# Attention of batches 2 to 4 placed beside the MLPs, MLPs in two phases over 384 and 768 tokens, scores of two heads side by side

## The diff under test

The kernel is written anew as one list of pieces of work (`order`), which every engine walks from its first entry to its last. The pieces are, for a pair of heads: q and k transposed (Q), v split (V), scores (S), exponentials (E), the division by the row sums (N), probabilities transposed (T) and multiplied with v (PV0, PV1); and for a block of tokens: the RMS norm and split (R, X), gate and value products (G, U), down products (D, DL). The first batch's attention stands alone at the front. The MLPs then take four blocks, of 384, 384, 768 and 768 tokens, both MLPs of a block one after the other. The second batch's attention is spread over the first block's MLPs, the third and fourth batch's over the second block's. Each MLP of a block has two phases: first all gate and value products, with the hidden values kept in SBUF, then all down products. So weights are loaded and split 96 times instead of 144, and the lo parts of the weights move from DVE to POOL. The gate uses a tanh in place of the sigmoid. The two heads of a pair sit in rows 0 to 63 and 64 to 127 of one tile, and their score matmuls are issued alternately, each over 64 rows; the two 64-row tails are put into one 128-row tile. The loops are gone: the instruction streams are straight.

```diff
-    T = 384
-    BLOCKS = TOKENS // T
+    BLOCK_HALVES = (1, 1, 2, 2)
+    STAGE1 = 2
+    MLPS = 2
+    LAST_F = 2
...
+    def phase_order(ph):
+        t, m = phases[ph]
+        for j in range(FT):
+            for h in range(halves(ph)):
+                yield "G", ph, j, h
+                yield "U", ph, j, h
...
+        for f in range(FT - LAST_F):
+            yield "D", ph, f, 0
...
+        for a in range(accs(ph)):
+            yield "DL", ph, a, 0
...
+    done_by = {0: 2 * BATCH_PAIRS, 1: 4 * BATCH_PAIRS}
+    for t in range(len(BLOCK_HALVES)):
+        mlp = [x for m in range(MLPS) for x in phase_order(t * MLPS + m)]
+        now = []
+        if t in done_by:
+            end = rest.index(("PV1", done_by[t] - 1, 1, 0)) + 1
+            now, rest = rest[:end], rest[end:]
+        cut = mlp.index(("D", t * MLPS + 1, 1, 0))
...
+        for x in mlp:
+            order.append(x)
+            cm += mlp_cost(*x)
+            while now and ca * total_m <= cm * total_a:
+                ca += att_cost(*now[0])
+                order.append(now.pop(0))
...
+    S_RINGS = ((4, 5), (0, 1))
+    R_RING, R_RING_FIRST = (6, 7), (6, 7, 2, 3)
...
+        GV_RING, WO_RING, U_RING = 2, 3, 3
...
+            def gv_lo(n):
+                pool.wait_ge(gv_hi_done, n + 1)
+                flat = "p a t f -> p (a t f)"
+                nc.gpsimd.tensor_tensor(gv_sp[n % GV_RING][:, LO, :, :, :].rearrange(flat), raw_gv[n % 2][:, :, :, :].rearrange(flat),
+                                        gv_sp[n % GV_RING][:, HI, :, :, :].rearrange(flat).bitcast(FP32), ALU.subtract
+                                        ).then_inc(gv_lo_done, 1)
...
+            def gv_hi(n):
+                act.wait_ge(raw_gv_loaded[n % 2], (n // 2 + 1) * 32)
+                if n >= GV_RING:
+                    ph, j = divmod(n - GV_RING, FT)
+                    act.wait_ge(val_ready, q0[ph] + (j + 1) * halves(ph))
...
+                elif kind == "S":
...
+                    if b < FULL:
+                        w, qs = width(b), slice(b * P, (b + 1) * P)
+                        for wq, wk in PASSES:
+                            for hh in range(2):
+                                part = slice(hh * D, hh * D + D)
+                                nc.tensor.matmul(psum[:, s_banks[n][hh], 0:w], q_t[par][part, wq, qs], k_t[par][part, wk, 0:w],
+                                                 start=(wq, wk) == PASSES[0], stop=False)
...
+                elif kind in ("G", "U"):
+                    n, g = a * FT + b, kind == "U"
...
+                    if kind == "G":
+                        pe.wait_ge(gv_lo_done, n + 1)
+                    if turn(a, b, c) >= ring:
+                        pe.wait_ge(u_done, q0[a] + turn(a, b, c) - ring + 1)
+                    else:
+                        bank_free(a, bank, pe)
+                    for kt in range(KT):
+                        if b == 0 and kind == "G":
+                            pe.wait_ge(xs_done, rows0[a] + c * KT + kt + 1)
+                        for w, x in PASSES:
+                            mm = nc.tensor.matmul(psum[:, bank, 0:W], w_sp[:, w, int(g), kt, :], x_sp[:, x, kt, c * W:(c + 1) * W],
...
```

More of the change, by code:

```diff
@@ L30, in attention_moe_program @@
     PAIRS = HEADS // 2
+    BATCH_PAIRS = H // 2
     TOKENS = B * S
@@ L41, in attention_moe_program @@
     FT = DF // P
-    T = 384
-    BLOCKS = TOKENS // T
-    STEP = 4
+    UNITS = PAIRS * TILES
+    SLOTS = 3
     LAG = 2
[L46 to L54, removed]
-    def width(i):
-        return min(P * (i + 1), S)
@@ L60, in rows @@
-    def rows(i):
-        return min(P, S - P * i)
+    Q0 = 2 * P
+    Q1 = S - Q0
+    PT_LEN = TILES * Q1
+    PT_C0, PT_C1 = FULL * Q1, (FULL - 1) * Q1
+    PB = TILES * P
+    P_LEN = PB + FULL * P
+    W = 384
+    BLOCK_HALVES = (1, 1, 2, 2)
+    BLOCK_FIRST = (0, 1, 2, 4)
+    STAGE1 = 2
+    MLPS = 2
+    LAST_F = 2
+    XCOLS = 3 * S
+    assert TAIL == 64 and D == 64 and FULL == 4 and TOKENS == 6 * W and KT == 4 and B == 4
+    HI, LO = 0, 1
+    PASSES = ((HI, HI), (HI, LO), (LO, HI))
@@ new lines, in width, with unit, attention_order @@
+    def width(i):
+        return P * (i + 1)
+    def unit(p, i):
+        return p * TILES + i
+    def attention_order():
+        for u in range(3):
+            yield "Q", 0, u, 0
+        yield "V", 0, 0, 0
+        for n in range(UNITS + LAG):
+            p, i = divmod(n, TILES)
+            p2, i2 = divmod(n - LAG, TILES)
+            if n < UNITS:
+                yield "S", p, i, 0
+            if n >= LAG:
+                yield "T", p2, i2, 0
+            if 1 <= n <= UNITS:
+                yield ("N",) + divmod(n - 1, TILES) + (0,)
+            if n >= LAG:
+                yield "T", p2, i2, 1
+            if n < UNITS:
+                yield "E", p, i, 0
+            if n >= LAG and i2 == 1:
+                yield "PV0", p2, 0, 0
+            if n >= LAG and i2 == FULL:
+                yield "PV1", p2, 0, 0
+                yield "PV1", p2, 1, 0
+                if p2 + 1 < PAIRS:
+                    yield "V", p2 + 1, 0, 0
+            if n < UNITS and p + 1 < PAIRS and 1 <= i <= 3:
+                yield "Q", p + 1, i - 1, 0
@@ new lines, in att_cost, with halves, accs @@
+    def att_cost(kind, p, i, x):
+        if kind == "T":
+            return (330 if x == 0 else 220) if i == FULL else (i + 1) * 109
+        if kind == "S":
+            return 930 if i == FULL else (460, 490, 650, 810)[i]
+        return {"Q": 436, "PV0": 916, "PV1": 860}.get(kind, 10)
+    phases = [(t, m) for t in range(len(BLOCK_HALVES)) for m in range(MLPS)]
+    PHASES = len(phases)
+    def halves(ph):
+        return BLOCK_HALVES[phases[ph][0]]
+    def accs(ph):
+        return (KT if phases[ph][1] == 0 else W // P) * halves(ph)
@@ new lines, in prep_order @@
+    def prep_order(t):
+        for h in range(BLOCK_HALVES[t]):
+            yield "R", t, h, 0
+        for h in range(BLOCK_HALVES[t]):
+            for c in range(KT + 1):
+                yield "X", t, h, c
+    def phase_order(ph):
[4 more added lines that the diff above has]
+                yield "U", ph, j, h
+        prep = list(prep_order(t + 1)) if m == 1 and t + 1 < len(BLOCK_HALVES) else []
+        for f in range(FT - LAST_F):
+            yield "D", ph, f, 0
+            for _ in range(halves(ph) + 1 if f > 0 else 0):
+                if prep:
+                    yield prep.pop(0)
+        for a in range(accs(ph)):
+            yield "DL", ph, a, 0
+            if prep:
+                yield prep.pop(0)
+        for x in prep:
+            yield x
@@ new lines, in mlp_cost @@
+    def mlp_cost(kind, ph, a, b):
+        if kind in ("G", "U"):
+            return 2080
+        n = accs(ph) * 3 if kind == "D" else 3 * LAST_F
+        return n * (227 if phases[ph][1] else 173) if kind in ("D", "DL") else 10
+    att = list(attention_order())
+    first = att.index(("PV1", BATCH_PAIRS - 1, 1, 0)) + 2
+    order, rest = att[:first], att[first:]
+    order.insert(40, ("W0", 0, 0, 0))
+    for x in prep_order(0):
+        order += rest[:2]
+        rest = rest[2:]
+        order.append(x)
@@ new lines, in attention_moe_program @@
+    done_by = {0: 2 * BATCH_PAIRS, 1: 4 * BATCH_PAIRS}
[6 more added lines that the diff above has]
+        cut = mlp.index(("D", t * MLPS + 1, 1, 0))
+        total_m = sum(mlp_cost(*x) for x in mlp[:cut])
+        total_a = sum(att_cost(*x) for x in now)
+        cm = ca = 0
+        for x in mlp:
+            order.append(x)
+            cm += mlp_cost(*x)
+            while now and ca * total_m <= cm * total_a:
+                ca += att_cost(*now[0])
+                order.append(now.pop(0))
+        assert not now
@@ new lines, in attention_moe_program @@
+    assert not rest
+    S_RINGS = ((4, 5), (0, 1))
+    R_RING, R_RING_FIRST = (6, 7), (6, 7, 2, 3)
+    place = {x: n for n, x in enumerate(order)}
+    first_mlp = min(place[x] for x in order if x[0] in ("R", "G"))
+    EARLY = first_mlp - 12
+    ring_use, ring_bank, ring_before, ring_held = {}, [], [], {}
+    for x in order:
+        if x[0] in ("T", "Q", "PV0", "PV1"):
+            n = len(ring_bank)
+            now = R_RING_FIRST if place[x] < EARLY else R_RING
+            bank = now[n % len(now)]
+            ring_use[x] = n
+            ring_bank.append(bank)
+            ring_before.append(ring_held.get(bank))
+            ring_held[bank] = n
@@ new lines, in attention_moe_program @@
+    RINGS = len(ring_bank)
+    s_banks, s_before, s_held = [], [], {}
+    for n in range(UNITS):
+        now = S_RINGS[n % 2] if place["S", n // TILES, n % TILES, 0] < EARLY else S_RINGS[0]
+        s_banks.append(now)
+        s_before.append(s_held.get(now))
+        s_held[now] = n
+    q0, rows0, y0, rms0 = [], [], [], []
+    nq = nx = ny = nr = na = 0
+    acc0 = []
+    for ph, (t, m) in enumerate(phases):
+        q0.append(nq)
+        nq += FT * halves(ph)
+        rows0.append(nx)
+        nx += KT * halves(ph)
```

(194 more changed lines are left out.)

1102 lines of the change are left out of this document (495 added, 607 removed).

## What the kernel has to compute

```python
# attention, per head
s_pos = np.maximum(s, 0.0)
cum = np.cumsum(s_pos, axis=-1)
bias = -(cum[:, :, :, None] - cum[:, :, None, :])
scores = np.where(causal, -1e9, scale * (q @ k.T) + np.minimum(bias, 0.0))
attn = softmax(scores)                 # minus the row's max, over (sum + 1e-9)
x = (attn @ v), heads laid side by side: 2304 tokens x 512
# first MLP
xn = x / np.sqrt(np.mean(x * x) + 1e-6) * rms_g
x = (silu(xn @ w_gate) * (xn @ w_val)) @ w_out
# second MLP, with its own weights
out = (silu(x @ w2_gate) * (x @ w2_val)) @ w2_out
```

## Baseline

| | |
|---|---|
| time, median of 3 runs (lowest to highest) | 1209.75 us (1208.53 to 1210.74) |
| span of the profiled execution | 1209.7 us; that execution's own time lies within the runs above |
| PE busy | 1165.0 us, 96%, 6868 matmuls |
| DVE busy | 810.3 us, 67% |
| ACT busy | 611.2 us, 51% |
| POOL busy | 159.1 us, 13% |
| chain that ended last, by engine | PE 74%, DVE 1%, the others under 1% |
| DMA | 142.35 MB, mean 118 GB/s |

### Profiler output for the unedited kernel

How to read it: one execution, slowest core, us unless ns; L and a number is a source line. 1 busy time by engine, 2 the same in 40 slices (tenths; PEclk the granted TensorE clock), 3 DMA queues, 4 the chain that set the end, 5 groups by cost and what they waited for, 6 DMA issues and landing times.

```text
span 1209.7 us, 22115 instructions
## 1 busy us (share of the span) xinstructions
PE 1165.0 (96%) x6868; PEld 1095.3 (91%) x6868; DVE 810.3 (67%) x1608; ACT 611.2 (51%) x1221; POOL 159.1 (13%) x220
## 2 busy tenths in 40 slices
PE   4999999997999999999999999999999999999997
PEld 3787888875999999999999999999999999999997
DVE  6897989985757567585675656656566565565553
ACT  4897989984434344444444433434434444443432
POOL 3455656563000000000000000000000000000000
PEclk9998999996999999999999999999999999999999
DMA  7333333300434444434444444445444454444442
GB/s 184 99 99 85 88 86 94 92 20 18 130 116 119 131 126 134 130 104 139 121 131 130 129 131 123 120 123 157 131 127 145 122 152 130 130 146 127 145 130 62
DMA packets 238851, 142.35 MB, mean 118 GB/s; under 512 B 66448, under 2 KB 213904, under 8 KB 238800
## 3 DMA queue, kind: packets, MB, share of 16 engines
q1 hardware_dynamic: 235776, 135.78, 39.9%
q10 hardware_dynamic: 3024, 5.97, 1.4%
HBM read 136.91 MB, written 4.79 MB: 117 GB/s over the span
## 4 chain that ended last, share of the span: by engine, by line
PE 74%; DVE 1%; ACT 0%; issue 0%; POOLq 0%; POOL 0%; DVEq 0%
PE psum L741 49%; PE psum L776 24%; PE psum L183 0%; DVE rinv L194 0%; DVE gv_sp L702 0%; POOLq L675 0%; DVE u_raw L753 0%; DVE silu L751 0%; ACT u_sp L757 0%; ACT out_sb L786 0%; DVE x_n L723 0%; POOL sq L173 0%; ACT sig L747 0%; DVE xs L728 0%; DVE u_sp L761 0%
## 5 line engine op out<-in xcount | busy, mean ns | idle before, releaser
L741 PE MATMUL psum<-xs,gv_sp 128*128 128x384 f32 x3456 | 625.2, 335 | 1.0 <-DVE gv_sp L702 1.0
L741 PEld LDWEIGHTS psum<-xs,gv_sp 128*128 128x128 f32 x3456 | 604.5, 188 | 8.4 <-issue 1.4
L747 ACT ACTIVATE sig<-psum 128x384 f32<-128x384 f32 x144 | 70.9, 492 | 329.7 <-PE psum L741 329.6
L702 DVE TENSOR_TENSOR gv_sp<-raw_gv,gv_sp 128x1024 fp32r<-128x1024 f32 x144 | 176.7, 1227 | 61.5 <-ACT gv_sp L695 60.9
L751 DVE TENSOR_TENSOR silu<-psum,sig 128x384 f32<-128x384 f32 x144 | 80.0, 556 | 185.3 <-ACT sig L747 185.1
L757 ACT ACTIVATE u_sp<-u_raw 128x384 fp32r<-128x384 f32 x144 | 75.7, 526 | 192.1 <-DVE u_raw L753 192.1
L776 PE MATMUL psum<-wo_sp,u_sp 128*128 128x512 f32 x648 | 161.6, 393 | 0.8 <-DVE u_sp L761 0.8
L776 PE MATMUL psum<-u_sp,wo_sp 128*128 128x384 f32 x864 | 161.3, 334 | 0.0
L695 ACT ACTIVATE gv_sp<-raw_gv 128x1024 fp32r<-128x1024 f32 x144 | 151.2, 1051 | 5.2 <-issue 2.1
L776 PEld LDWEIGHTS psum<-u_sp,wo_sp 128*128 128x128 f32 x864 | 150.8, 188 | 0.0
L776 PEld LDWEIGHTS psum<-wo_sp,u_sp 128*128 128x128 f32 x648 | 120.5, 188 | 23.2 <-DVE u_sp L761 1.3
(11 more groups left out here) (77 smaller groups left out, 942.7 us busy)
## 6 DMA issues: line engine op xcount, KB each, us to landing
raw_gv<-in_moe_w_gate SPq DMA_DIRECT2D x144, 256.0 KB, 3.1
raw_gv<-in_moe_w_val SPq DMA_DIRECT2D x144, 256.0 KB, 3.6
raw_wo<-in_moe_w_out SPq DMA_DIRECT2D x144, 256.0 KB, 2.7
cum_bc<-cum_scratch SPq DMA_DIRECT2D x28, 288.0 KB, 3.3
out<-out_sb ACTq DMA_DIRECT2D x6, 768.0 KB, 3.6
q_raw<-in_q SPq DMA_DIRECT2D x32, 128.0 KB, 2.3
k_raw<-in_k SPq DMA_DIRECT2D x32, 128.0 KB, 2.3
v_raw<-in_v SPq DMA_DIRECT2D x32, 128.0 KB, 2.3
```

The source lines that it names most:

```text
L702: nc.vector.tensor_tensor(gv_sp[par][:, LO, :, :, :].rearrange(flat), raw_gv[par][:, :, :, :].rearrange(flat), gv_sp[par][:, HI, :, :, :]. ...
L741: mm = nc.tensor.matmul(psum[:, gv_bank(par) + a, 0:T], gv_sp[par][:, w, a, c, :], xs[tb][:, x, c, :], start=(c == 0 and (w, x) == PASSES[ ...
```

## On the chip

The kernel now needs 10.5% more time.

| | before | after |
|---|---|---|
| time, median (lowest to highest) | 1209.8 us (1208.53 to 1210.74, 4 runs) | 1336.07 us (1333.09 to 1339.03, 4 runs) |
| ratio to before | | 1.1046 (95% interval 1.1023 to 1.1069) |
| span of the profiled execution | 1209.7 us | 1337.2 us |
| PE busy | 1165.0 us, 96% | 1182.0 us, 88% |
| DVE, ACT, POOL busy | 810.3, 611.2, 159.1 us | 581.2, 531.6, 501.4 us |

What follows compares the result with a forecast made beforehand. TensorE was taken to bound both stages: 90 us first batch, 900 us MLPs and 132 us other pairs made 1122 us, with phase ends 1138 us. It predicted 1140 us, between 1100 and 1185 us; faster at 0.87.

Steps and rivals of the forecast that it cites:

- 90 us for the first batch: Attention ahead of the MLPs: about 20 us of start, four pairs and the pipeline's fill, together 90 us.
- 16 us for phase ends: Two-phase MLPs: at each of eight phase ends accumulators must leave PSUM first, 2 us each, raising 1122 to 1138 us.
- The other twelve pairs cost TensorE's time alone: Attention after the first batch: only TensorE's time counts, 11 us a pair instead of 15, 132 us in all.
- Four pairs at 14 to 16 us: First batch's attention, which alone pays the full attention time: four pairs of heads at 14 to 16 us.
- The MLPs keep their 900 us: MLP stage: TensorE never rests there and every matmul is kept, so some 900 us stay.
- The way to the slow side: Weight splits: GpSimd's 2.5 us low part delays 48 steps by 2 us each, about 1235 us; slower given 0.11.

## Looking back

### Why the prediction was wrong

The prediction was 1140 us, from 90 us for the first batch, 900 us for the MLPs, 132 us for the other twelve pairs at 11 us each, and 16 us for phase ends. Measured, by stage, with the MLPs of the first two blocks taken from a run in which attention and MLPs stood apart (349 us), so that the split of the middle stage is an estimate:

| | predicted | measured | difference |
|---|---|---|---|
| up to the first gate matmul | 90 | 149 | +59 |
| twelve pairs beside the first two blocks (579 - 349) | 132 | 230 | +98 |
| MLPs and phase ends (349 + 609) | 916 | 958 | +42 |
| span | 1138 | 1337 | +199 |

The kernel before had its first gate matmul at 300 us and spent 910 us from there. Against it, attention takes 79 us more (149 + 230 - 300) and the MLPs 48 us more (958 - 910).

- **The main cause of the measured outcome** is the pace of the rewritten attention, 79 of the 127 us by this account. A pair of heads alone takes 26.6 us, where it took 16 us, with no engine full and TensorE's clock at 0.63. The pieces of one unit (a block of query rows of a pair) stand in all queues so that each waits for the one before on another engine: VectorE's reciprocals, for instance, came 5.4 us after the row sums, behind a subtraction that waited for TensorE. Moving two kinds of pieces in the order, with no instruction added or taken away, took the kernel from 1336 us to 1293 us, and a pair to 17.9 us where the clock stayed up. Against that pair, the 26.6 us hold 2.2 us more in which TensorE is idle and 6.5 us more in which it is busy: the waits cost most by way of the clock. That much is shown; the rest of the attention's loss was not taken apart further.
- **"The other twelve pairs cost TensorE's time alone" is the step that failed most: it put their waits at nothing, and they took 230 us for 132.** TensorE's own work was sized well: in the timeline of the first two blocks attention's matmuls fill 146 us, 12.1 us a pair against 11 forecast. But TensorE takes its queue in order, and 62 us of waiting stand ahead of those pieces: 33 us for VectorE's low parts of the transposed probabilities, 4 us for POOL's divisions, 3 us for other work of VectorE, and 22 us for which the profile names nothing. (The other 22 of the 230 us were not taken apart.) Running beside other work hides a wait only if other work stands in the queue just there. Placing beside was nevertheless worth it: with attention and MLPs apart the kernel took 1421 us in its one run.
- **"Four pairs at 14 to 16 us" failed** (26 to 28 us from one to the next) for the same reason, and for the clock on top: with the better order, the same 103 matmuls of a pair took 17.9 us at a clock of 0.99 and 23.6 us at 0.64. The prediction took the pace of the kernel before as given, though the order that made it was being replaced. Inside a batch that pace was read rightly (15.7 us; the twelve heads in 100 us make 16.7, with a change of batch among them). The second pair's q and k also came late: TensorE waited 11.7 us for them at 15 to 27 us, behind weights in the same DMA queue.
- **"The MLPs keep their 900 us"** held for the two blocks of 768 tokens (609 us for 600). The 2 us added for each phase end came from no row, and no run shows them: in these two blocks TensorE waits 2.7 us in all, for low parts of the hidden values. The step failed for the blocks of 384: each took 173 to 176 us alone instead of 150 us. In their down phases TensorE waited 9 and 12 us for the low part of the hidden values, which takes VectorE 1.31 us instead of 0.56 us while POOL subtracts; the rest of the 23 to 26 us was not taken apart. With the weights' low parts on VectorE again the whole kernel took 1315 us, 21 us less.
- **The way to the slow side named the wrong wait.** POOL's subtraction of 1024 columns did take 2.4 us (2.5 were forecast), but TensorE's gate and value matmuls waited for it 5 us in the whole run, not 2 us in each of 48 steps. The forecast weighed the new work on POOL and not the order of the attention.

Three explanations fell: that placing beside costs (apart, it is 85 us slower), that the weights' low parts on POOL are the main cause (21 us of 126), and that the transposes stand too close behind the scores (three units instead of two took the better-ordered kernel from 1293 us to 1319 us). By the account above, the better-ordered kernel at 1293 us spends 335 us on attention (128 + 555 - 349) and still 958 us on the MLPs: of the 83 us that remain against the kernel before, 35 us lie in attention and 48 us in the MLPs, so the blocks of 384 would be the next thing to mend. No run tried that order together with the low parts on VectorE. Left open are also which waits make up the 35 us, and why the larger distance lost 25 us.

### What to carry to other kernels

When work is put beside other work to fill an engine, add up not only the engine's own time but the waits that its in-order queue will meet: for each piece, ask which engine finishes what it needs, and what stands in its queue between. A pace measured in the old order is no price for the same work in a new one. And if VectorE and POOL are to subtract at the same time, price the subtraction by a row in which both are at work.

### What the runs showed of the hardware

Filling TensorE's waits brought its clock back. With 103 matmuls in a pair the granted clock of one stretch was 0.64; with 206 in a stretch of the same work it was 1.00, and that stretch was 3.7 us shorter. The Trainium skill says in "TensorE: Matmul & The Clock Gate", section "What's actually happening", that the throttled state is the default and activity releases it; the run with extra matmuls agrees (0.64 without them, 1.00 with them). The number of matmuls alone does not tell the clock: the pair just before had the same 103 and a clock of 0.99. A mean of 0.64 is a mix of the two levels, 1.2 and 2.4 GHz. The same five matmuls of these two pairs, one at the upper level and one in the slow stretch (start, us):

```profile
66.10 0.82 PE L971 MATMUL psum<-pt_lo,v_sp 128*128 128x320 f32 x5
...
86.22 1.41 PE L971 MATMUL psum<-pt_lo,v_sp 128*128 128x320 f32 x5
```

In the changed kernel the clock was at 0.67 from 40 to 160 us, where TensorE seldom stood still for long at once (4.7 us at the most), but waited again and again ahead of its pieces, mostly 0.5 to 3 us each time.

VectorE's subtraction is slow beside POOL's. The timeline of the changed kernel, in a down phase beside which no attention runs:

```profile
372.92 1.27 POOL L592 TENSOR_TENSOR wo_sp<-raw_wo,wo_sp 128x512 fp32r<-128x512 f32 x1 [3.20 <-ACT wo_sp L777]
373.18 1.41 DVE L660 TENSOR_TENSOR u_sp<-u_raw,u_sp 128x384 fp32r<-128x384 f32 x1 [1.05 <-ACT u_sp L784]
```

VectorE's subtraction starts 0.26 us after POOL's and ends 0.4 us after it (374.59 against 374.19 us); alone it took 0.56 us in the kernel before. POOL's took its usual time here (1.27 us, mean 1.36 us). The Trainium skill, "SBUF — State Buffer", section "SBUF: two separate sides", says that a VectorE operation with two inputs in SBUF and a GpSimd operation that reads SBUF need the same pair of ports, which one holds for its whole instruction while the other is blocked. The trace agrees that VectorE loses time: the mean was 1313 ns beside POOL and 663 ns when POOL had no weights to subtract. That the one holds the ports for its whole instruction, no row here shows by itself.
